# Attention and two MLPs on one core: reciprocals of the softmax sums by way of DRAM, values in two banks

**Profile.** One profiled execution on the slowest core, in us unless ns is written; L12 is line 12 of the kernel. 1 busy time (PEld: TensorE's weight loads), 2 busy tenths in 40 slices (PEclk: granted clock), 3 DMA queues, 4 the chain that ended last, 5 costly groups with the idle time before them and its releaser, 6 DMA issues.

```text
span 764.7 us, 12846 instructions
## 1 busy us (share of the span) xinstructions
PE 749.3 (98%) x4902; PEld 675.3 (88%) x4902; DVE 391.0 (51%) x622; ACT 284.4 (37%) x639; POOL 182.8 (24%) x177
## 2 busy tenths in 40 slices
PE   9998999999999999999999999999899999999998
PEld 8877888888888999999999999999788888888886
DVE  4875778778774321222212212124885665656653
ACT  3545676676774221222312212224123222322231
POOL 4516766665630270000000000003620000000000
PEclk9998999999999999999999999999999999999999
DMA  8695688676630060000000000000000000000001
GB/s 249 200 251 189 171 218 200 172 185 170 173 106 1 1 220 1 1 1 0 0 0 0 0 0 0 0 1 28 27 1 28 27 14 27 14 27 27 14 27 41
DMA packets 26056, 53.80 MB, mean 70 GB/s; under 512 B 5168, under 2 KB 13360, under 8 KB 26032
## 3 DMA queue, kind: packets, MB, share of 16 engines
q1 hardware_dynamic: 26032, 53.47, 24.9%
HBM read 41.19 MB, written 7.55 MB: 64 GB/s over the span
## 4 chain that ended last, share of the span: by engine, by line
PE 83%; DVE 9%; DMA 3%; SPq 2%; issue 1%; ACT 1%; POOL 1%; DVEq 0%; ACTq 0%; POOLq 0%
PE ps L678 26%; PE ps L795 13%; PE ps L770 12%; PE ps L741 12%; PE ps L603 6%; PE ps L635 4%; DVE kst L1049 2%; PE ps L779 2%; PE ps L572 2%; PE ps L573 2%; DMA w_raw<-w_out 2%; DVE wb_lo L1165 1%; DMA raw<-w 1%; PE ps L583 1%; PE ps L584 1%
## 5 line engine op out<-in xcount | busy, mean ns | idle before, releaser
L678 PE MATMUL ps<-x_hi,wa_hi 128*128 128x384 f32 x384 | 129.4, 337 | 0.8 <-DVE x_lo L1112 0.8
L678 PE MATMUL ps<-x_hi,wa_lo 128*128 128x384 f32 x384 | 129.0, 336 | 0.0
L678 PE MATMUL ps<-x_lo,wa_hi 128*128 128x384 f32 x384 | 128.9, 336 | 0.0
L1117 DVE TENSOR_TENSOR ab<-a_sb,ps 128x384 f32<-128x384 f32 x48 | 26.6, 554 | 194.2 <-ACT a_sb L893 194.2
L860 ACT ACTIVATE prob<-ps,nmax 128x128 f32<-128x128 f32 (+2 forms) x144 | 78.4, 551 | 49.3 <-DVE nmax L1083 49.3
L678 PEld LDWEIGHTS ps<-x_hi,wa_hi 128*128 128x128 f32 x384 | 72.6, 189 | 1.1 <-issue 1.0
L1083 DVE TENSOR_REDUCE nmax<-ps 128x1 f32<-128x384 f32 (+4 forms) x112 | 68.0, 620 | 10.8 <-PE ps L586 4.6
L678 PEld LDWEIGHTS ps<-x_lo,wa_hi 128*128 128x128 f32 x384 | 72.6, 189 | 0.0
L678 PEld LDWEIGHTS ps<-x_hi,wa_lo 128*128 128x128 f32 x384 | 72.5, 189 | 0.0
L893 ACT ACTIVATE a_sb<-ps 128x384 f32<-128x384 f32 x48 | 23.6, 492 | 127.2 <-PE ps L678 127.2
L603 PE MATMUL ps<-ident,prob 128*128 128x128 f32 x384 | 62.7, 286 | 6.4 <-DVE xT L1106 5.1
(11 more groups left out here) (133 smaller groups left out, 1533.7 us busy)
## 6 DMA issues: line engine op xcount, KB each, us to landing
qraw<-qT SPq DMA_DIRECT2D x32, 288.0 KB, 4.3
kraw<-kT SPq DMA_DIRECT2D x32, 288.0 KB, 4.8
kb<-kst SPq DMA_DIRECT2D x16, 288.0 KB
out<-osb SPq DMA_DIRECT2D x18, 256.0 KB, 2.0
vv<-v_main SPq DMA_DIRECT2D x16, 256.0 KB, 4.2
raw<-w SPq DMA_DIRECT2D x8, 512.0 KB, 6.7
w_raw<-w3T SPq DMA_DIRECT2D x7, 512.0 KB, 4.2
w_raw<-w_out SPq DMA_DIRECT2D x8, 256.0 KB, 4.8
```

The costliest lines, as they stand in the source:

```text
L678: mm = e.matmul(o, x[:, f, ws], y[:, k, :], start=(k == 0 and t == 0), stop=(k == KT - 1 and t == 2))
L1117: e.tensor_tensor(ab[:, f % 2, :], a_sb[:, f % 2, :], ps[:, 2 * (f % 2) + 1, 0:NT], ALU.mult)\
```

**Old kernel.**

- time, median of three runs: 763.69 us (763.33 to 764.06)
- profiled execution, its own time: 766.46 us
- its span: 764.7 us
- TensorE matmul, busy: 749.3 us, 98% of the span
- VectorE, busy: 391.0 us, 51%
- ScalarE, busy: 284.4 us, 37%
- GpSimd, busy: 182.8 us, 24%
- 100 to 150 us: TensorE, VectorE, ScalarE, GpSimd busy: 49.62, 39.37, 35.92, 35.42 us
- 100 to 150 us: DMA share, moved: 0.78, 194 GB/s

**Task.**

```python
# 4 batches x 8 heads, 576 positions, head dimension 64
scores = q @ k.T / 8, causal; bias = min(-(cum_i - cum_j), 0), cum = cumsum(max(s, 0))
attn = exp(scores + bias - max)
attn = attn / (sum(attn) + 1e-9)
x = (attn @ v) as 2304 x 512
x = ((x @ w1) * (x @ w2)) @ w3 @ w_out          # 512 -> 1024 -> 1024 -> 512
h = x @ w_in; solu = h * softmax(h)
out = layernorm(solu, g) @ w_out2
```

**Patch.** The reciprocals are turned as one 128 x 128 block (the nine columns and zeros) into bank 5 beside the tail's, VectorE copies eight rows of it to `rT`, and the DMA queue stores them to DRAM and reads them back to `rmain`, each row broadcast to 64 partitions. The four spreading transposes and ScalarE's two copies are gone. In the queue's program the store and the loads for pair p - 2 stand at the end of `load_pair(p)`. The values of even and odd pairs go to banks 6 and 7, and `divide_main` stands at u = 4 in VectorE's program where it stood at u = 1.

```diff
-RB = 7
+RC = 3 * P
+DIVIDE_AT = 4
...
-            rinv = sb(ph, "rinv", [P, NSTAT, 1])
-            rwide = sb(ph, "rwide", [P, 2 * QT, D])
+            rinv = sb(ph, "rinv", [P, P])
+            rT = sb(ph, "rT", [2 * QT, P])
...
+            def store_r(p):
+                e.wait_ge(rT_ready, p + 1)
+                e.dma_start(r_dram[p % 2].rearrange("t c n -> (t c) n"), rT[:, :]).then_inc(r_stored, 16)
+
+            def load_r(p):
+                e.wait_ge(r_stored, 16 * (p + 1))
+                since(e, xmain_ready, p)
+                for c in range(2):
+                    dst = rmain[64 * c:64 * c + 64, :].rearrange("p (t n) -> p t n", n=P)
+                    e.dma_start(dst, r_dram[p % 2][:, c, :].partition_broadcast(64)).then_inc(rmain_loaded, 16)
...
             def load_pair(p, par, more=True):
...
                 e.wait_ge(pv_all, p - 1)
                 load_v(p, par)
+                store_r(p - 2)
+                load_r(p - 2)
...
             load_v(PAIRS - 1, 1)
+            for p in range(PAIRS - 3, PAIRS):
+                store_r(p)
+                load_r(p)
...
-                e.transpose(ps[:, TB + NU % 2, P:2 * P], rinv[:, NSTAT - 1, :].broadcast_to([P, P]), ident[:, :])\
+                e.transpose(ps[:, TB + NU % 2, RC:RC + P], rinv[:, :], ident[:, :])
+                e.transpose(ps[:, TB + NU % 2, P:2 * P], rinv[:, NSTAT - 1:NSTAT].broadcast_to([P, P]), ident[:, :])\
                     .then_inc(trans_done[NU], 1)
...
-                    since(e, xmain_ready, p)
+                    since(e, xmain_ready, p - 1)
...
-                        mm = e.matmul(ps[64 * c:64 * c + 64, OB, P * t:P * t + P], v[:, c, j, :],
+                        mm = e.matmul(ps[64 * c:64 * c + 64, OB + par, P * t:P * t + P], v[:, c, j, :],
...
                 e.wait_ge(pT_ready[NU], p + 1)
+                e.wait_ge(rT_ready, p + 1)
...
-            def spread_rinv(p):
-                e.wait_ge(rwide_ready, p + 1)
-                for t in range(QT):
-                    mm = e.transpose(ps[:, RB, P * t:P * t + P],
-                                     rwide[:, 2 * t:2 * t + 2, :].rearrange("p c d -> p (c d)"), ident[:, :])
-                mm.then_inc(rinv_spread, 1)
...
-            def widen_rinv(p):
...
-                e.activation(rwide[:, :, :], rinv[:, 0:2 * QT, :].broadcast_to([P, 2 * QT, D]), ACT.Copy)\
-                    .then_inc(rwide_ready, 1)
-
-            def copy_rinv(p):
...
-                e.activation(rmain[:, :], ps[:, RB, :], ACT.Copy).then_inc(rmain_ready, 1)
...
                     e.tensor_copy(pT[:, PTOFF[NU]:PTW], ps[:, TB + NU % 2, 0:2 * P]).then_inc(pT_ready[u], 1)
+                    since(e, r_stored, 16 * p)
+                    e.tensor_copy(rT[:, :], ps[0:2 * QT, TB + NU % 2, RC:RC + P]).then_inc(rT_ready, 1)
...
-            def divide_main(p):
-                e.wait_ge(rmain_ready, p + 1)
+            def divide_main(p, par):
+                e.wait_ge(rmain_loaded, 32 * (p + 1))
                 e.wait_ge(pv_main, p + 1)
-                e.tensor_tensor(xT[:, bass.ds(p * S, QT * P)], ps[:, OB, :], rmain[:, :], ALU.mult)\
+                e.tensor_tensor(xT[:, bass.ds(p * S, QT * P)], ps[:, OB + par, :], rmain[:, :], ALU.mult)\
                     .then_inc(xmain_ready, 1)
...
-                    if u == 1 and before:
-                        divide_main(p - 1)
+                    if u == DIVIDE_AT and before:
+                        divide_main(p - 1, 1 - par)
```

More of the change, by code:

```diff
@@ L72, with attention_mlp @@
 OB = 6
-RB = 7
-def attention_mlp(nc, qT, kT, v_main, v_tail, s_in, w3T, w_out1, w12, w_in, w_out2, g, w3o_dram, rel_dram, out):
+RC = 3 * P
+DIVIDE_AT = 4
+def attention_mlp(nc, qT, kT, v_main, v_tail, s_in, w3T, w_out1, w12, w_in, w_out2, g, w3o_dram, rel_dram, r_dram, out):
     f32, f32r, bf16 = mybir.dt.float32, mybir.dt.float32r, mybir.dt.bfloat16
@@ L197, in attention_mlp @@
         pT_ready = sems("pT_ready", NU + 1)
-        klo_ready, rwide_ready, rinv_spread = sem("klo_ready"), sem("rwide_ready"), sem("rinv_spread")
-        rmain_ready = sem("rmain_ready")
+        klo_ready, rT_ready = sem("klo_ready"), sem("rT_ready")
+        r_stored, rmain_loaded = sem("r_stored"), sem("rmain_loaded")
         pv_main, pv_all, xmain_ready, x_ready = sem("pv_main"), sem("pv_all"), sem("xmain_ready"), sem("x_ready")
@@ L381, in _ @@
             step(e.memset(one[:, :, :], 1.0))
+            step(e.memset(rinv[:, NSTAT:], 0.0))
             step(e.memset(eighth[:, :, :], SCALE))
@@ L703, in pair @@
                             transpose_last(p)
-                            spread_rinv(p)
                         next_scores(u)
@@ L867, in sums @@
                 e.activation(rsume[:, :], rsum[:, par, :], ACT.Copy, bias=EPS_SUM).then_inc(rsume_ready, 1)
-            def widen_rinv(p):
-                e.wait_ge(rinv_ready, p + 1)
-                since(e, rinv_spread, p)
-                e.activation(rwide[:, :, :], rinv[:, 0:2 * QT, :].broadcast_to([P, 2 * QT, D]), ACT.Copy)\
-                    .then_inc(rwide_ready, 1)
-            def copy_rinv(p):
-                e.wait_ge(rinv_spread, p + 1)
-                since(e, xmain_ready, p)
-                e.activation(rmain[:, :], ps[:, RB, :], ACT.Copy).then_inc(rmain_ready, 1)
             def copy_pT(p, u):
@@ L898, in pair @@
                 for u in range(NU):
-                    if u == 5:
-                        widen_rinv(p)
                     if u in ACT_COPIES:
@@ L904, in pair @@
                         copy_pT(p, NU - 1)
-                    if u == NU - 1 and not more:
-                        copy_rinv(p)
                     if u < 3:
@@ L914, in pair @@
                         mlp1_hidden(0, u - 3)
-                    if u == NU - 1 and more:
-                        copy_rinv(p)
                     if u == 0 and not more:
@@ L1128, in pair @@
                         e.wait_ge(rsume_ready, p + 1)
-                        e.reciprocal(rinv[:, :, 0], rsume[:, :]).then_inc(rinv_ready, 1)
+                        e.reciprocal(rinv[:, 0:NSTAT], rsume[:, :]).then_inc(rinv_ready, 1)
                     if u not in ACT_COPIES and u < NU - 1:
@@ L1157, in _ @@
             pair(PAIRS - 1, PAIRS // 2 - 1, 1, True, False)
-            divide_main(PAIRS - 1)
+            divide_main(PAIRS - 1, 1)
             divide_tail(PAIRS - 1)
@@ L1273 @@
     args.append(nc.dram_tensor("rel_dram", (PAIRS, NB, 2, 2, S), f32).ap())
+    args.append(nc.dram_tensor("r_dram", (2, QT, 2, P), f32).ap())
     args.append(nc.dram_tensor("out", (TOK, DM), f32, kind="ExternalOutput").ap())
```

**After the run.** Change in run time: +5.1%.

The changed kernel takes 801.88 us (median of four runs, 800.74 to 805.37) where the kernel before takes 763.88 us beside it: a ratio of 1.0507, 95% interval 1.0478 to 1.0536. It is slower by 38 us.

The account below looks back on a forecast made before the run. Each attention pair was bounded by a TensorE stretch, then VectorE's gapless work. Late rows, the larger term, taken at 2.6 us in 13 pairs, added 34 us, giving 797 us, between 769 and 822; slower with 0.82.

Parts of the forecast that it names:

- The queue's term: Attention stage: store waits behind k and v loads, rmain lands late, copy starts 1.3 to 3.3 us later; 13 x 2.6 = 34 us.
- The rT copy's term: In VectorE's gapless stretch of each attention pair, copying rT adds about 0.25 us; alone, 16 pairs cost about 4 us.
- TensorE's saving: Four spreading transposes (0.60 us) become one turn: at most 0.45 us of TensorE a pair, mostly becoming a longer wait.
- The other side: Rows land before VectorE's idle 1.35 us, rT copy hidden, TensorE saves 5 us: 758.5 us; faster by over 0.2%: 0.13.

**Why the prediction was right, and where it was not.**

The forecast was 797 us, between 769 and 822, slower; 801.88 us was measured.

**The main cause.** The reciprocals' rows come back too late, and VectorE, whose program is in order, stands in front of the division for them: 52.1 us over 15 divisions, 10.5 of them at the first. The copy of the u = 5 transposes stands behind that division, and TensorE waits for the copy. In the loop the lateness feeds itself: the next k loads wait for VectorE's `kst` operation behind the division (`kst` makes the low part of k), and the next store leaves behind those loads. This loop made pairs of 13.7 to 16.0 us in place of some 11.6. With the wait alone taken away (the divisions of 13 pairs multiplied by ones) the kernel took 775.7 us; with the division put a pair later, and nothing left out, 776.9 us; with the store alone put ahead of the k loads, 774.3 us. With the late division, the early store and the loads behind the next pair's `kb` together it took 764.4 us, a ratio of 1.0009 to the kernel before. So the whole loss lies in where the store, the loads and the division stand.

**The queue's term, right in mechanism and near in size.** The store was to leave behind the k and v loads, to land 2 to 3 us later, and the rows 2.0 us or more after the loads' issue. Measured: 3.5 us from the store's issue to the loads' (148.15 to 151.66), and 3.1 us from a load's issue to its landing. The copy was to start 1.3 to 3.3 us late; in the pair at 150 us it was 3.25 us (TensorE done at 153.06, copy at 156.31). That the total came so close is partly luck. The sum was 13 pairs at 2.6 us, 34 us. Eleven pairs lengthened, by 2.8 us each, 30.6 us, and the first division, which the sum did not set apart, added 7.4. And the sum took the lateness of one pass as the price of a pair, where the pair's length is that of the loop.

The Trainium skill bears on the store's 3.5 us, under DMA: Bandwidth & Descriptors, section "Queues, rings and completion order": the increment of a DMA's semaphore lands only after every earlier write of the same DMA engine. By that rule, a small store behind large loads is told as late as they are; the trace agrees, with 3.5 us behind the k and v loads and 1.2 us where none stood ahead. It does not show whether the store's bytes were late, too, or only the report.

**The rT copy's term, wrong by itself.** "By this alone 16 pairs cost about 4 us" took VectorE's stretch, from the copy of the u = 5 transposes to the tail's division, for work without a gap, to which 0.25 us is added. The copy of the reciprocals' rows to `rT` did take 0.27 us, but with it in place and the waits gone the kernel was at 1.0009, with pairs of 11.61 and 11.69 us by turns, and with the copy moved to ScalarE they were 11.65 us. What failed is the reading of a busy row as work: the 2.01 us of `kst` in the kernel before hold a wait for GpSimd's weight split, and in the pairs read the operation ends 1.20 to 1.22 us after that split wherever it begins beside it. Begun 0.20 us nearer to the split's end it took 1.80 us. The copy filled a hidden wait. In the changed kernel itself the copy stands in the loop between the division and `kst`, and there is no hidden wait behind it (`kst` takes 1.36 us); what it costs there no run shows.

**TensorE's saving, right in kind.** Three transposes of four went, and the prediction had the saving turn into a longer wait. In the run at 764.4 us TensorE waits 0.30 us for the tail's division where it waited 0.17 us, and the pair is as long as before.

**What the prediction left out.** It counted one victim of the store's wait, VectorE; the other is SyncE. Its program stood 40.1 us for the stores in the changed kernel, as a link of the loop. Once VectorE's wait was gone SyncE's stop grew (60.7 us with the late division alone, 63.2 us with the divisions by ones), put `kb` behind (a copy of k with the bias rows, loaded by the same queue for each pair), and cost TensorE waits of up to 2.9 and 3.3 us, with slow matmuls at the lower clock after them: the 12 to 13 us that these two runs kept. With the stop gone, at 764.4 us, TensorE waited for `kb` nowhere.

**The other side.** The prediction's way to a faster kernel, 758.5 us, needed the rows to land within VectorE's idle 1.35 us, the copy hidden and the saving counted in full. The first two came true when the steps were moved; the third did not, since the pair was as long as a loop through GpSimd: 7.22 us of GpSimd's work without a gap, 1.22 us to the end of `kst`, and 3.20 us until TensorE freed GpSimd again, 11.64 us in all.

**What to carry to other kernels.**

Data that leaves by a store and comes back by a load costs two landings in a row, and whatever the queue holds ahead of the store adds to the first: place store, load and use by these landings, with other work of the queue between store and load, so that the queue's in-order program does not stop for the store either. Follow such a chain until it closes: where its last step releases the first one of the next round, the round takes the chain's whole sum. When a wait is taken out, look for the next one behind it before calling the rest a cost of something else. And where an operation's duration differs between two runs on the same shape (2.01 and 1.36 us here), ask what ran beside it before taking the row for work.

**What the runs showed of the hardware.**

**VectorE held by GpSimd inside a busy row.** VectorE's `kst`, with two inputs in SBUF, took 1.36 us beside an idle GpSimd and 1.80 to 2.01 us when it began during GpSimd's weight split, ending 1.20 to 1.22 us after it in the pairs read. The profile counts the wait as busy time. It goes the other way, too: in the kernel before, a split that began at 104.33 us, 0.69 us after `kst`, took 2.27 us in place of 1.27 and ended 1.15 us after `kst`. The Trainium skill has this in SBUF — State Buffer, section "Who interferes with whom": a VectorE instruction with two SBUF inputs contends with a GpSimd instruction that reads SBUF, and the later one is blocked. The trace agrees.

**TensorE's clock after some waits.** The run with the divisions by ones, in windows from the end of TensorE's wait for `kb`, the copy of k that every score reads (us; PE, PEld, DVE, ACT and POOL busy with counts; the granted clock is the number behind them, then DMA share and GB/s):

```profile
135.00:138.00 3.00, 2.87 (x14) 2.78 (x14) 0.64 (x2) 1.02 (x5) 0.30 (x1) 0.52 0.99 227
138.00:142.00 4.00, 4.00 (x31) 3.45 (x31) 1.29 (x2) 1.29 (x5) 3.92 (x5) 0.51 0.26 59
142.00:146.00 4.00, 4.00 (x54) 3.24 (x53) 3.62 (x7) 1.72 (x5) 1.71 (x2) 1.00 0.85 226
```

And its rows of TensorE from the timeline, with the multiplications by v (24 matmuls) of two pairs, one before the wait and one behind it:

```profile
112.13 1.53 PE L659 MATMUL ps<-pT,vv 128*64 128x128 f32 x24
```

```profile
135.13 0.47 PE L595 MATMUL ps<-kst,qhi 128*128 128x128 f32 x1 [2.30 <-DMA kb<-rel_dram]
...
138.36 2.83 PE L659 MATMUL ps<-pT,vv 128*64 128x128 f32 x24
```

After 2.30 us of idle TensorE got 0.51 to 0.52 of its clock, the 1.2 GHz level, for some 7 us, and the same 24 matmuls took 2.83 us in place of 1.53. The long pair there (16.68 us against 11.22) is 2.3 us of wait and some 3 us of slow matmuls. In the changed kernel the idle of 2.78 us before 157.13 was followed by matmuls of the usual length (0.30 us) and a granted clock of 1.00, but one of 2.35 us before 170.87 by the lower level:

```profile
172.00:176.00 4.00, 4.00 (x41) 3.00 (x39) 2.95 (x6) 0.46 (x2) 0.00 (x0) 0.59 0.82 204
```

So the idle time by itself does not tell when the clock falls; what does was not tried. Nor is the lower clock what the changed kernel lost its time to: it was low in part of five of the eleven pairs, which took 13.9 to 14.6 us against 13.7 to 16.0 in the other six, and VectorE's wait for the rows was the shorter there, 2.1 to 3.1 us against 3.5 to 5.6. The loop set the pair at either clock.
